# Identity matmuls ahead of the transposes of the first attention batch, and four chunk splits moved from GpSimd to VectorE

**Profile.** The page is one execution under the profiler, slowest core; times in us unless marked ns, Lnnn a source line. Parts: engine busy times, 40 slices in busy tenths (PEclk is TensorE's granted clock), DMA queues, the critical chain, the costliest instruction groups (busy, mean ns, idle before and its releaser), DMA issues.

```text
span 1113.6 us, 17828 instructions
## 1 busy us (share of the span) xinstructions
PE 1096.4 (98%) x7001; PEld 1009.6 (91%) x7001; DVE 646.4 (58%) x1112; ACT 374.5 (34%) x606; POOL 34.2 (3%) x36
## 2 busy tenths in 40 slices
PE   8989999999999999999999999999999999999998
PEld 5779999999999898998898899899889889989987
DVE  5676665556556776574475376457537536654742
ACT  2336664344323322232233133223213313322421
POOL 3440000000000000000000000000000000000000
PEclk7669999999997999999999999999999999999999
DMA  7353212222230110120021022003003101200111
GB/s 185 109 180 85 63 43 68 77 77 71 66 109 19 57 58 19 40 94 20 13 82 39 18 58 74 19 30 102 19 0 94 38 19 57 75 19 19 38 38 47
DMA packets 30226, 65.00 MB, mean 58 GB/s; under 512 B 12396, under 2 KB 14700, under 8 KB 30188
## 3 DMA queue, kind: packets, MB, share of 16 engines
q1 hardware_dynamic: 30188, 64.47, 19.2%
HBM read 62.10 MB, written 2.36 MB: 58 GB/s over the span
## 4 chain that ended last, share of the span: by engine, by line
PE 95%; DVE 2%; issue 1%; DMA 1%; ACT 0%; SPq 0%; DVEq 0%
PE ps L1136 56%; PE ps L1407 31%; PE ps L1208 2%; PE ps L1163 2%; PE ps L1359 1%; PE ps L1177 1%; PE ps L1213 1%; DMA kt<-kT 1%; PE ps L1225 1%; PE ps L1157 0%; PE ps L1188 0%; DVE w_lo L703 0%; DVE mx L710 0%; SPq L341 0%; DVE xs L745 0%
## 5 line engine op out<-in xcount | busy, mean ns | idle before, releaser
L1136 PE MATMUL ps<-w_hi,h_hi 128*128 128x512 f32 x576 | 224.4, 390 | 0.0
L1136 PE MATMUL ps<-w_lo,h_hi 128*128 128x512 f32 x576 | 224.2, 389 | 0.0
L1136 PE MATMUL ps<-w_hi,h_lo 128*128 128x512 f32 x576 | 224.2, 389 | 0.0
L640 ACT ACTIVATE h_hi<-h 128x1024 fp32r<-128x1024 f32 (+1 forms) x80 | 77.2, 975 | 253.7 <-PE ps L1136 218.2
L1016 DVE SCALAR_TENSOR_TENSOR acc<-ps,prob_e,acc 128x512 f32<-128x512 f32 x63 | 47.3, 750 | 190.6 <-PE ps L1136 190.6
L1407 PE MATMUL ps<-x_hi,w_hi 128*128 128x288 f32 x512 | 151.6, 296 | 0.0
L1407 PE MATMUL ps<-x_hi,w_lo 128*128 128x288 f32 x512 | 151.2, 295 | 0.0
L1407 PE MATMUL ps<-x_lo,w_hi 128*128 128x288 f32 x512 | 151.0, 295 | 0.0
L1136 PEld LDWEIGHTS ps<-w_hi,h_lo 128*128 128x128 f32 x576 | 108.1, 188 | 22.4
L1136 PEld LDWEIGHTS ps<-w_lo,h_hi 128*128 128x128 f32 x576 | 108.1, 188 | 22.2
L1136 PEld LDWEIGHTS ps<-w_hi,h_hi 128*128 128x128 f32 x576 | 108.1, 188 | 22.0
(11 more groups left out here) (130 smaller groups left out, 1784.9 us busy)
## 6 DMA issues: line engine op xcount, KB each, us to landing
raw<-w SPq DMA_DIRECT2D x64, 512.0 KB, 3.5
raw<-w_up SPq DMA_DIRECT2D x24, 512.0 KB, 3.6
raw<-w_out SPq DMA_DIRECT2D x16, 384.0 KB, 3.0
vw<-v SPq DMA_DIRECT2D x10, 252.0 KB
qt<-qT SPq DMA_DIRECT2D x4, 576.0 KB, 4.8
kt<-kT SPq DMA_DIRECT2D x4, 576.0 KB, 6.1
v<-v SPq DMA_DIRECT2D x8, 288.0 KB
out<-acc SPq DMA_DIRECT2D x9, 256.0 KB, 2.0
```

What stands on the lines that cost most here:

```text
L640: nc.scalar.activation(h2_hi[:, idx % 2, f0:f1, :], h2[:, f0:f1, t * P:(t + 1) * P], ACT.Relu).then_inc(h2_hi_ready, 1)
L1136: done = nc.tensor.matmul(dst, a, b, start=first and n == 0, stop=last and n == len(terms) - 1)
```

**Old kernel.**

| | us |
|---|---|
| median of 3 runs (lowest, highest) | 1115.21 (1111.56, 1116.13) |
| the profiled execution, its own time | 1115.4 |
| its span, first to last instruction | 1113.6 |
| PE busy in the span | 1096.4 |
| DVE, ACT, POOL busy | 646.4, 374.5, 34.2 |
| mean granted clock of TensorE | 0.969 |

**Reference program.**

```python
def _attn_ref(q, k, v):                    # q, k, v: [2, 8, 576, 64]
    q_d, k_d, v_d = (a.reshape(B, H, 144, 4, D).mean(axis=3) for a in (q, k, v))
    out_up = np.repeat(sm_attn(q_d, k_d, v_d), 4, axis=2)     # softmax attention over 144 means
    mask = np.abs(pos[:, None] - pos[None, :]) < 4            # and a local one, 7 keys wide
    ...
    return out_up + out_local
def _moe_ref(x, w_gate, w_val, w_out):     # x [1152, 512], d_ff 1536
    g = x @ w_gate
    return (g / (1 + np.exp(-g)) * (x @ w_val)) @ w_out
def _moe2_ref(x, w_gate, w1, w2):          # 8 experts of 1024, all on every token
    P = exp(x @ w_gate - max), then 8 rounds of row and column normalising
    return sum over e of P[:, e:e + 1] * (np.maximum(x @ w1[e], 0) @ w2[e])
```

**Modification.** In `unit_transpose`, for the units 2 to 13 of the first batch, two bf16 matmuls of the 128x128 identity with itself, read four times over (512 columns), go into the bank that the transposes will fill. They stand behind the waits for `setup` and `pt_ready`, and the wait for `e_ready` is moved behind them. The transposes then overwrite what they left. The four low parts of `ring_lo` leave POOL's queue; DVE makes them at the end of its steps 8 to 11.

```diff
+        KEEP = 2
...
-            for n in range(SLOTS):
-                pool.wait_ge(w_hi, n + 1)
-                nc.gpsimd.tensor_tensor(ring_lo[:, n, :], raw[:, n, :], ring_hi[:, n, :].bitcast(F32),
-                                        ALU.subtract).then_inc(w_ready, 1)
...
                 if is_unit(s - O_LAG):
                     normalise(s - O_LAG)
+                if W_STEP < s <= W_STEP + SLOTS:
+                    chunk(s - W_STEP - 1, CH)
...
-                pe.wait_ge(e_ready, u + 1)
                 pe.wait_ge(setup, len(OFFSETS) + 3)
                 if before(u) is not None:
                     pe.wait_ge(pt_ready, before(u) + 1)
+                if b == 0 and u >= 2:
+                    for _ in range(KEEP):
+                        nc.tensor.matmul(ps[:, bank(u) + T_BANK, :], ident_b[:],
+                                         ident_b[:].unsqueeze(1).to_broadcast([P, 4, P]), start=True, stop=True)
+                pe.wait_ge(e_ready, u + 1)
```

**Effect.** Run time went down by 0.62%.

| | before | after |
|---|---|---|
| median of 12 runs each (lowest, highest), us | 1115.22 (1111.33, 1117.08) | 1107.94 (1103.74, 1110.30) |
| ratio, with its 95% interval | | 0.9938 (0.9923 to 0.9953) |
| the profiled execution, us | 1115.4 | 1108.17 |
| its span, us, and mean granted clock | 1113.6, 0.969 | 1106.4, 0.983 |

The change made the kernel 0.6% faster, 7.3 us at the median. That is inside the range of 1097 to 1111 and the sign is right, but the forecast was 1104, with 1101 to 1107 as the band around it. The runs of the changed kernel lie in two groups: five at 1103.7 to 1104.6 us with a granted clock of 0.986 or 0.987, seven at 1107.7 to 1110.3 with 0.979 to 0.983. The profiled run is of the second group.

The account below looks back on a forecast made before the run. PE was taken as the bound, 95% of the 1113.6 us span. Full clock from 28 us and the removed stall start the third gated item at 70.6, not 82.6: 12.0 gained, 1103.4, stated as 1104; range 1097 to 1111.

Parts of the forecast that it names:

- The main mechanism: First batch's attention: the added 512-column pairs bring PE's clock from 1.2 to 2.4 GHz.
- The removed stall: PE's 5.83 us wait from 53.5 to 59.3, behind DVE's `x_lo` and POOL's subtractions, was to go.
- my own signs: Half clock on in 35 to 50 us, or a DVE subtraction of over 3 us, would prove the forecast wrong.
- the collisions' rival: DVE subtractions meeting POOL's value sums: 2 more collisions of 2.3 us than reckoned, 1108; chance 0.13.
- Start of step 4: Scores of step 4 start at 23.56 + 0.85 = 24.4 us, one pair at half clock later.
- The grant: Full clock comes in the first batch's attention at 28 us, with 21 and 35 as the ends.
- Steps 8 to 12: Steps 8 to 11 take 15.6 us at 3.9 each, step 12 3.0, POOL 2.0; step 13 begins at 58.6.
- The tail: Step 13 to the third gated item: 11.96 us instead of 15.59, half-clock part 8.97 shrinking to 4.5, two pairs costing 0.86.
- The one that ended slower: The clock doesn't come in the attention, pairs lie on the path at half clock: 6.8 us slower, 1122; chance 0.09.
- The clock is lost again: PE idles in steps 8 to 11, steps 10 to 13 run at half clock: 7.6 us lost, about 1111; chance 0.15.
- POOL and DVE collide in earnest: Seven or so instruction pairs can meet POOL's stretches at 36.9 and 46.35 us: 1108; chance 0.13.
- The likeliest case: The forecast itself, 1104 with 1101 to 1107, allowing 2.0 us for POOL and some risk of one clock loss; chance 0.50.

Follow-up runs that it names:

- e1: Identity pairs as in the change but the four low parts left on POOL, against the kernel before: 1110.05 us, ratio 0.9968.
- e4: The change with seven 16-column matmuls in place of each pair of 512-column ones, against the kernel before: 1113.62 us, ratio 1.0003.
- e2: The four low parts moved to DVE, without identity pairs, against the kernel before: 1111.95 us, ratio 0.9980.
- e5: The unaltered change measured again, against the kernel before: 1108.55 us, ratio 0.9950.
- e10: The change with four identity matmuls for each of units 0 to 3, POOL's value sums left early, against the kernel before: 1101.48 us, ratio 0.9890.
- e7: The change with POOL's value sums late and four identity matmuls for units 0 to 3, then two, against the kernel before: 1096.89 us, ratio 0.9850.
- e8: The change with POOL's value sums late and one identity matmul a unit instead of two, against the kernel before: 1103.36 us, ratio 0.9910.
- e3: The change with POOL's second-batch value sums and their loads put behind that batch's queries, against the kernel before: 1105.76 us, ratio 0.9922.
- e6: The change with POOL's value sums late and four identity matmuls a unit instead of two, against the kernel before: 1100.65 us, ratio 0.9885.

**Why the prediction came out as it did.**

**The main mechanism was right.** With the pairs the clock comes in the local units (e1 against before), and with thin matmuls in their place neither the clock nor the time improves (e4 against the change). PE had no idle time to fill in that stretch, 30.70 of 30.70 us busy, so it isn't being busy that brought the clock. Which property of a 512-column matmul does it isn't separated: it has more columns for a weight load, but it also takes more of PE's time than the seven thin ones, and it uses bf16 and all 128 rows where the scores use 64. The removed stall is a second, smaller part (e2). The moved wait cost nothing that shows.

**By my own signs it was in part wrong.** A DVE subtraction of over 3 us was to prove me wrong, and one took 3.10. PE's wait for the exponential was 3.44 us, not under 1, and the clock didn't last to the logits. The median lies just outside the 1101 to 1107 of the forecast, at the 1108 of the collisions' rival, which had a chance of 0.13. The five runs near 1104 us don't confirm the path either. None of these five has a trace, but e5's profiled run took 1104.47 us: its third gated item starts at 70.23 us, where I said 70.6, and it got there with the clock held from 11.1 us on and lost twice later, not with a grant at 28 us and steps of 3.0 and 3.9. That agreement is luck.

**The sum missed by 4.7 us**: the third gated item came at 75.35 us, not 70.6. The start of it, first in the kernel before, then in the changed one (scores of step 3; of steps 3 and 4):

```profile
18.72 1.24 PE L1163 MATMUL ps<-kd,qd 64*72 64x144 f32 x8
```

```profile
20.06 1.24 PE L1162 MATMUL ps<-kd,qd 64*72 64x144 f32 x8
...
25.73 1.20 PE L1162 MATMUL ps<-kt,qt 64*120 64x126 f32 x8
```

Step by step:

- *Start of step 4*, forecast 24.4, measured 25.73. The 0.85 for a pair at half clock was right: from the scores of step 3 to those of step 4 it took 5.67 us, against 4.84 before, 0.83 more. The 1.3 us were there at step 3 already, at 20.06 instead of 18.72; in this run the clock fell earlier, at 16.6 instead of 18.0, and I had taken the start over from one trace of before.
- *The grant*, set at 28 us, came at 33.7, inside the ends that I gave. Step 8 began at 40.93 instead of 38.0: 1.3 us from the start, 1.6 from the late grant less what the steps of 2.8 us gave back.
- *Steps 8 to 12*, forecast 15.6 + 3.0 + 2.0 = 20.6 us, measured 61.54 - 40.93 = 20.6. The sum is right by luck, its terms are not: the first two steps took 2.8 us each, since PE didn't feel DVE's later chunks yet, and one step took 8.0, with the collision and the lost clock in it.
- *The tail* was mis-sized: 11.96 us forecast, 75.35 - 61.54 = 13.8 measured. I halved PE's half-clock time from step 13 on. But at full clock DVE is a bound there too, and PE waits for exponentials (0.51 and 0.68 us): from the scores of step 13 to the first gated item it took 5.59 us, where my halving and the two pairs give 6.06 / 2 + 0.86 = 3.9. I had checked DVE's 2.68 us for the other steps and left it out for this one.

**The rivals.** The one that ended slower is excluded for two 512-column matmuls: the median is faster and the clock came in the traces of the change. With thin ones (e4) its first half is what happened, a clock that came no sooner, at a time that wasn't slower but the same. "The clock is lost again" did happen in the profiled run, at 50.8 us by the stall that I had named; it cost less than the 7.6 us that I gave it, since the clock was back after 6.8 us. "POOL and DVE collide in earnest" is the same event seen from its cause. I had given them separate chances and prices; e10 against e7 shows them as one, at 4.6 us for two meetings. In the traces of the change, e5 and e10 every such stall of 2 to 3.4 us went with a fall of the clock, in the stall or within 1.6 us of its end. The likeliest case had allowed 2.0 us for the collision and some of the clock in one more; step 10 alone took 8.0 us instead of 3.9.

**The rules that I drew on.** The rule of the Trainium skill (TensorE: Matmul & The Clock Gate, Why this matters for your kernels) to keep TensorE continuously busy isn't borne out as worded: as the profile counts it, PE was busy for 34.10 of 34.10 us in e4 at half clock, and for 43.63 of 48.80 us in e7 at full. I also wrote that the trace of before speaks for the other rule, the one on transposes. It doesn't show it: transposes are 0.99 of the 4.45 us of a local step, and no run takes them apart from the scores and value products. The rule of the Trainium skill on VectorE and GpSimd (SBUF — State Buffer, Who interferes with whom) agrees with the collisions shown here, 8.22 us for `x_lo` in e1 the longest.

**Open.** What decides in a given run whether the clock falls at 15 to 18 us, and when two matmuls a unit bring it back, isn't settled: the change and e5 are one kernel, and their two traces differ in it. The traces hold a hint. Those of e5 and e8 show half clock once at 7.6 to 11.8 us; PE then waited just once between 12 and 17 us, for 1.00 and 0.75 us, and kept the clock. Those of the change, e1, e3 and e6 lack that early stretch; PE waited twice, for 1.3 to 1.8 and for 1.45 us, and the clock fell between 16.2 and 18.8 us. The trace of before has the early stretch and lost the clock all the same, so it stays a hint. Nothing was tried on the 10 to 17 us at half clock around the routing logits. The third gated item starts at 69.53 us in e6 and 3.8 us sooner in e7. By the traces 2.3 of that are there at step 4 (24.96 against 22.66), where e7's clock had held, and the other 1.5 are e7's fewer matmuls in the local units.

**What to carry to other kernels.**

Read the granted clock beside the busy share, by stretches: a PE that is busy all the time at half clock is a stage to be freed, and discardable matmuls with many columns freed it here, best where they began before the first fall and were enough to hold the clock in every run. Then look for whatever stalls PE in that stage, since at full clock a stall of 2 us or more cost its length and the clock as well. And when a stage gets twice as fast on one engine, check the engine behind it for each step of the sum, the last ones included. Before you credit a few us to an edit, look at how long the clock was low in stages that the edit doesn't touch.

**What the runs showed of the hardware.**

- The level didn't follow PE's busy time: 54.4 us at half clock with PE 97% busy (e2), 48.8 us at full clock with PE 89% busy (e7).
- The routing logits, 72 matmuls of 16 columns, went with half clock in every trace, with PE busy all the time: 10.2, 13.7 or 17.1 us (e7, the change, e5).
- POOL instructions that follow each other closely keep a DVE subtraction out for the whole series: `x_lo`, 0.40 us alone, took 6.03 us behind three (before) and 8.22 us behind four (e1).
- POOL suffers from the meeting as well: its `vd` addition takes 1.27 us alone and 2.12 us beside DVE's subtractions (the change; 2.13 in e10).
- A kernel's own spread went with the clock: 11.7 us between the fastest and slowest of six runs with one filler (e8), 0.9 us with four (e6). The granted clock was 0.994 in e8's fastest run and 0.983 in its slowest.
